# Input chunks loaded in two halves, one after the other, in a fused retention, mixer and MLP kernel

### What is the reference?

```python
def _attn_ref(q, k, v):                       # (2, 8, 768, 64) each
    state = zeros((B, H, D, D))
    for t in range(S):
        state = gamma * state + einsum('bhd,bhe->bhde', k[:, :, t], v[:, :, t])
        y[:, :, t] = scale * einsum('bhd,bhde->bhe', q[:, :, t], state)

def _moe_ref(x, w_theta, w_tok_r, w_tok_i, w_ch):   # x: (2, 768, 512)
    theta = x @ w_theta
    zr, zi = x * cos(theta), x * sin(theta)
    y = einsum('ts,bsd->btd', w_tok_r, zr) + einsum('ts,bsd->btd', w_tok_i, zi)
    u = x + y
    return u + maximum(u @ w_ch, 0)

def _moe2_ref(x, w_tok1, w_tok2, w_ch1, w_ch2):
    h = maximum(x.transpose(0, 2, 1) @ w_tok1, 0) @ w_tok2
    u = x + h.transpose(0, 2, 1)
    return u + maximum(u @ w_ch1, 0) @ w_ch2

# the result: _moe2_ref(_moe_ref(x = the heads of _attn_ref side by side))
```

### Which lines change?

Every chunk from the fourth on (g = 3 to 11) is loaded as two halves of 512 KB: q and k by columns first, and k and v by rows when the first half has landed (`half_in`). A chunk's load is issued when the chunk before it has landed, where before only its place had to be free. The token thirds go out three chunks later, each behind a chunk's second half and after a product with theta's weights; their conversion on ScalarE and GpSimd moves one round later. The load of `tok[1]` moves behind all chunks. On ScalarE and VectorE the last x is taken first in its round. On TensorE, two of the six parts of mix step 1 go ahead of the turn of the last x.

```diff
+        half_in = sem("half_in")
...
             def load_chunk(g):
                 if g >= NQ:
                     sp.wait_ge(y_ready, g - NQ + 1)
-                sp.dma_start(qkv_in[:, g % NQ, :], qkv[g]).then_inc(chunk_in[g % NQ], 16)
+                    sp.dma_start(qkv_in[:, g % NQ, 0:2 * DM], qkv[g, :, 0:2 * DM]).then_inc(half_in, 16)
+                    sp.wait_ge(half_in, 16 * (g - NQ + 1))
+                    sp.dma_start(qkv_in[:, g % NQ, 2 * DM:4 * DM], qkv[g, :, 2 * DM:4 * DM]).then_inc(chunk_in[g % NQ], 16)
+                else:
+                    sp.dma_start(qkv_in[:, g % NQ, :], qkv[g]).then_inc(chunk_in[g % NQ], 16)
...
             for g in range(2, NG):
                 if g == 2:
-                    sp.wait_ge(theta_in[0], 16)
-                elif g == 3:
-                    sp.wait_ge(theta_lo, 2)
+                    sp.wait_ge(chunk_in[0], 16)
+                else:
+                    sp.wait_ge(chunk_in[(g - 1) % NQ], 16 * ((g - 1) // NQ + 1))
                 load_chunk(g)
-                if 3 <= g < 9:
-                    load_third(g - 3)
-                if g == NG - 2:
-                    sp.wait_ge(tok_lo, 3)
-                    sp.dma_start(raw[:, 1, :], tok[1]).then_inc(w12_in1, 16)
+                if g >= 6:
+                    sp.wait_ge(theta_ready, g - 3)
+                    load_third(g - 6)
+            sp.wait_ge(tok_lo, 3)
+            sp.wait_ge(theta_ready, NG - 3)
+            sp.dma_start(raw[:, 1, :], tok[1]).then_inc(w12_in1, 16)
...
             for g in range(NG):                              # GpSimd
-                if 4 <= g < 10:
-                    token_low(1 - (g - 4) // 3, (g - 4) % 3)
+                if 5 <= g < 11:
+                    token_low(1 - (g - 5) // 3, (g - 5) % 3)
...
             for g in range(NG + 2):                          # ScalarE
+                if g == NG - 1:
+                    x_high(g)
                 if g >= 2:
                     cosine(g - 2)
-                if g < NG:
+                if g < NG - 1:
                     x_high(g)
...
-                if 3 <= g < 9:
-                    token_high(1 - (g - 3) // 3, (g - 3) % 3)
+                if 4 <= g < 10:
+                    token_high(1 - (g - 4) // 3, (g - 4) % 3)
...
             for g in range(2, NG + 2):                       # VectorE
+                if g == NG - 1:
+                    finish_x(g)
                 reduce_angle(g - 2)
                 if g + 1 < NG:
                     weigh(g + 1)
-                if g < NG:
                     finish_x(g)
-                if g + 1 < NG:
                     advance_inner(g + 1)
                     advance_outer(g + 1)
                 turn_parts(g - 2)
...
             def scores(g):                                   # TensorE
                 if g:
                     pe.wait_ge(chunk_in[g % NQ], 16 * (g // NQ + 1))
+                    if g >= NQ:
+                        pe.wait_ge(half_in, 16 * (g - NQ + 1))
...
             mix(0, range(0, 2))
             turn_x(NG - 2)
             mix(0, range(2, QB))
+            mix(1, range(0, 2))
             turn_x(NG - 1)
-            for s in range(1, STEPS):
+            mix(1, range(2, QB))
+            for s in range(2, STEPS):
                 mix(s)
```

### What does the profiler show before the change?

The page is one execution under the profiler, slowest core; times in us unless marked ns, Lnnn a source line. Parts: engine busy times, 40 slices in busy tenths (PEclk is TensorE's granted clock), DMA queues, the critical chain, the costliest instruction groups (busy, mean ns, idle before and its releaser), DMA issues.

```text
span 420.5 us, 8642 instructions
## 1 busy us (share of the span) xinstructions
PE 410.0 (98%) x3598; PEld 390.0 (93%) x3598; DVE 292.1 (69%) x422; ACT 179.7 (43%) x273; POOL 141.8 (34%) x128
## 2 busy tenths in 40 slices
PE   8959999999999999999999999999999999999997
PEld 4648888799999999999989999999999999999996
DVE  2656887689989997234433995666446899999941
ACT  1345666644445556212121267134336733355500
POOL 2545795410120003999260018199350100000000
PEclk9998999999999999999999999999999999999999
DMA  8776771775396112001110330001022965520121
GB/s 300 284 268 217 270 299 51 140 141 158 114 188 195 56 51 91 11 0 51 50 51 0 151 150 0 2 0 51 0 76 98 338 167 131 95 75 20 56 84 67
DMA packets 12485, 47.84 MB, mean 114 GB/s; under 512 B 1184, under 2 KB 3360, under 8 KB 10656
## 3 DMA queue, kind: packets, MB, share of 16 engines
q1 hardware_dynamic: 9632, 34.21, 22.1%
q0 software_dynamic: 2672, 12.98, 14.2%
q10 hardware_dynamic: 144, 0.11, 0.1%
HBM read 41.00 MB, written 6.29 MB: 112 GB/s over the span
## 4 chain that ended last, share of the span: by engine, by line
PE 93%; issue 2%; DVE 2%; ACT 1%; DMA 1%; POOL 1%; SPq 0%; ACTq 0%; DVEq 0%; POOLq 0%
PE ps L1281 85%; PE ps L1359 1%; PE ps L1318 1%; DMA qkv_in<-qkv 1%; PE ps L1476 1%; PE ps L1374 1%; PE ps L1336 1%; PE ps L1300 1%; ACT x_hi L696 0%; DVE w_sq L909 0%; DVE turn L962 0%; DVE ps L959 0%; ACT fold L709 0%; POOL x_lo L593 0%; POOL k_dec L579 0%
## 5 line engine op out<-in xcount | busy, mean ns | idle before, releaser
L1281 PE MATMUL ps<-tw,zs 128*128 128x384 f32 x504 | 88.1, 335 | 0.0
L1281 PEld LDWEIGHTS ps<-tw,zs 128*128 128x128 f32 x504 | 87.3, 188 | 0.1
L1281 PE MATMUL ps<-h_ops_c,w_even 128*128 128x384 f32 x288 | 50.6, 334 | 0.0
L1281 PEld LDWEIGHTS ps<-h_ops_c,w_even 128*128 128x128 f32 x288 | 50.0, 188 | 0.0
L1281 PE MATMUL ps<-u_a,w 128*128 128x384 f32 x210 | 39.9, 334 | 0.0
L1281 PE MATMUL ps<-u_b,w 128*128 128x384 f32 x210 | 39.9, 334 | 0.0
L727 ACT ACTIVATE zs<-z 128x768 fp32r<-128x768 f32 x28 | 23.5, 844 | 32.8 <-PE ps L1281 19.8
L1281 PEld LDWEIGHTS ps<-u_a,w 128*128 128x128 f32 x210 | 36.7, 188 | 0.0
L1281 PEld LDWEIGHTS ps<-u_b,w 128*128 128x128 f32 x210 | 36.7, 188 | 0.0
L1281 PE MATMUL ps<-ut,w_sq 128*128 128x384 f32 x192 | 35.5, 338 | 0.0
L1281 PE MATMUL ps<-w_sq,x_hi 128*128 128x512 f32 x96 | 32.3, 419 | 2.8 <-issue 1.8
(11 more groups left out here) (143 smaller groups left out, 778.0 us busy)
## 6 DMA issues: line engine op xcount, KB each, us to landing
qkv_in<-qkv SPq DMA_DIRECT2D x11, 1024.0 KB, 5.9
raw<-tok POOLq DMA_DIRECT2D x6, 1152.0 KB, 9.2
stage<-weights SPq DMA_DIRECT2D x11, 512.0 KB, 3.3
w_raw<-ch POOLq DMA_DIRECT2D x6, 768.0 KB, 7.0
cols_out<-res SPq DMA_DIRECT2D x2, 1536.0 KB, 5.2
total<-cols_out SPq DMA_DIRECT2D x4, 768.0 KB, 11.2
cols_out<-total SPq DMA_DIRECT2D x16, 192.0 KB, 1.8
raw<-tok SPq DMA_DIRECT2D x6, 384.0 KB, 6.6
```

Source lines behind the costliest of these rows:

```text
L1281: mm = pe.matmul(dst, left(l), right(r), start=first and n == 0, stop=last and n == 2, skip_group_check=True)
```

### How long did it take before?

| | |
|---|---|
| median of 3 runs | 421.41 us (421.33 to 423.6) |
| the profiled execution's own time | 422.64 us |
| its span in the trace | 420.5 us |
| TensorE busy | 410.0 us, 98% of the span |
| VectorE, ScalarE, GpSimd busy | 292.1, 179.7, 141.8 us |
| mean granted clock of TensorE | 0.996 |
| read from HBM, written | 41.00 MB, 6.29 MB |

### What happened to the run time?

The kernel now needs 4.4% more time.

The changed kernel takes 440.9 us (439.91 to 442.7), the kernel before 422.1 us in the same comparison: a ratio of 1.0435, 95% interval 1.0395 to 1.0475. The change costs 18.8 us. In the profiled execution the span is 438.3 us, 17.8 more than before.

A forecast was written before the change was run, and what follows sets the result against it. TensorE bounds the first 70 us; at 6.6 us a chunk the serial loads take over. Terms 3.9 + 1.4 + 1.5 less 0.84 us gave +6 us, shaded to +5: likeliest 426.5 us, range 417 to 432.

The forecast's parts named there:

- the loads in series: Chunk loads in the first 70 us: at 6.6 us a chunk they replace TensorE as the bound; slower had chance 0.68.
- The size of a step: One chunk's two half loads in series: 3.3 us a half, at best 6.6 us a chunk.
- The token thirds: Loads sharing the queue with the halves: an estimated 1.5 us added.
- The last x: TensorE's idle time around the last x: the new order may fill it, worth 0.84 us.
- TensorE's two breaks: Breaks of 1.78 and 2.49 us in a stretch of heavy transfers, claimed to shrink as the change thins load traffic.
- The other side: Chunk loads: if a lone half lands in about 2.6 us, they keep up and 6.8 us return, 415 us; faster 0.2.

### Why was the prediction right in direction and too small?

The main cause: from the fourth chunk on, each chunk pays two landings one after the other, 3.94 us each on the mean, so a chunk comes every 7.89 us (nine chunks from 15.78 to 86.80 us), while TensorE before needed one every 5.96 us (chunk 3's keys-and-values product at 22.02 us, chunk 11's at 69.66). The loads become the bound, and 440.9 us stand against 422.1. Moving only the wait between the halves, so that both travel at once, brought the kernel to 425.4 us. Whole chunks with the rest of the change kept took 420.0, and the serial loads put alone into the kernel before took 443.2 in one execution; the kernel before took 423.7 beside these runs.

- **That the loads in series would take over as the bound** was right. In the changed kernel the chain of waits runs through the loads from 6 to 88 us, and TensorE waits 14.3 us for the decayed keys, which GpSimd makes from a chunk once it has landed.
- **The size of a step was the term that failed.** The prediction took 3.3 us for a half, from weight pieces of the same size, so 6.6 us a chunk and 5.3 us for eight steps; it called 6.6 the best case and then reckoned with it. A half took 3.94. Between the keys-and-values products of chunks 3 and 11 the eight steps take 62.5 us, 7.82 each, against 47.6 before: 14.9 us. Counted along the loads, chunk 11's product starts 1.10 us after the landing at 86.80, 18.2 us late. Nine chunks of 6.6 us from 15.78 would have made it 6.6 us late, by estimate; the other 11.6 us are the nine times 1.29 us by which a chunk's 7.89 exceeds 6.6.
- **A part of that size is the layout.** The weight pieces lie contiguous in HBM; a half of a chunk is 128 rows of 4 KB, 8 KB apart. With the halves laid out contiguous a chunk took 7.15 us and the kernel 434.55, in one execution: the layout is 0.74 us of the 1.29. What makes the other 0.55 us was not settled.
- **A term was missing: the first serial chunk.** The prediction let the eight steps start where they had started. But chunk 3 itself, issued at the same time as before (15.78 us against 15.75), now lands after two halves, at 23.5 us, and its keys are ready at 24.6, where its product had started at 22.02. At 6.6 us a chunk this would have added 1.5 us to the sum. The product started later still, at 25.36 us, 3.3 us late, without a wait for keys: a break of TensorE of 1.80 us and a clock of 0.66 from 20 to 25 us came ahead of it. These did not lengthen the path, as TensorE then waited 3.48 us for the keys of chunk 4.
- **The token thirds were a small term**, put at 1.5 us without a row behind it. Chunks without a third behind them (3 to 5) take 7.80 us, those with one (6 to 11) 7.94: 0.8 us at most, which is within the 14.9. With contiguous halves both took 7.15.
- **The last x** was put at 0.84 us. The stretch from chunk 11's product to the end is 0.4 us shorter in the changed kernel, 350.4 against 350.8 us. With whole chunks it is 1.0 us shorter, and of TensorE's idle 0.84 us 0.18 are left. In the changed kernel the chain of waits goes there through the last token third, which lands at 88.0 us, and its conversion on ScalarE; what that costs was not separated.
- By the times of the products the loss is 3.3 us up to chunk 3's, 14.9 from there to chunk 11's, and 0.4 less behind it: 17.8 us, the difference of the spans. The sum of the prediction was +6, shaded to +5 without a reason.
- **That thinner traffic would shrink TensorE's two breaks**, of 1.78 and 2.49 us, was not shown. In the changed kernel a break of 1.80 us stands near the first one, and where the second was, TensorE waits for keys. With whole chunks and no third before 36 us the second break is 2.49 us as before; the first is 0.73, but TensorE came to it later (24.29 us against 23.42) and left it at nearly the same time (25.02 against 25.20). With both halves at once neither appears, but there TensorE waits for keys in that stretch. What makes the breaks stays open.
- **The other side, that the loads keep up and 6.8 us come back**, needed a half in about 2.6 us. The fastest half took 3.5 us, and 3.15 with the halves contiguous.

### What carries over to other kernels?

Before making each load wait for the landing of the one ahead, multiply the landing time by the landings per unit of work and set it beside the consumer's round: here 2 x 3.94 us against 5.96, a loss although the DMA engines were less busy than before (0.46 against 0.77 of their time from 32 to 37 us). Take the landing time from a load with the same rows and pitch, and count the first serial unit, which moves the start of all that follow. A change of several parts can hide a gain: with the loads as before and the rest of the change kept, this kernel took 420.0 us against 423.7, 1.1% less.

### What did the runs show of the hardware?

- The same 512 KB to 128 partitions landed in 3.4 us (median) from one contiguous block and in 4.1 us from 4 KB rows with a pitch of 8 KB; over the 18 halves loaded in series the means are 3.58 and 3.94 us.
- Two halves issued 0.37 us apart took 5.16 us together (chunks 4 to 6; 5.47 over chunks 3 to 5), where one after the other they took 7.80 (chunks 3 to 5): an added landing cost 2.3 to 2.6 us.
- TensorE's granted clock was 0.50 of full speed, the lower of its two levels, from 32 to 37 us of the changed kernel, right after TensorE had waited 3.48 us for keys. The slow products did not set the pace: the serial loads waited for TensorE to free a place only once, 3.2 us, and the chunk ahead, which they wait for too, landed 5.9 us after that.
